# Reordering the routing chain ahead of the expert loop, with separate tables of tokens and of gates

## The edit

The experts of the rows are taken from the raw logits, with no norm; the norm now enters the logits after the maximum is taken off. The last three row tiles' logits are computed ahead of the last transposes. On ScalarE a first Exp is put behind the root, and the softmax goes behind the hidden rows. The first product issues the eight passes that need only the high half of the rows, then waits for the low half, does the counts (slot tile 0 alone, first half alone) and the four passes of the low half. The table is split in two, both float32r: tokens, placed after half of the second product, and gates (a high and a low part, side by side), placed after it. The ids come from the token table with one operation each for gathering and scattering. The last low pieces of expert 0's weights are made before the last logits are read.

```diff
...
@@ -49,7 +49,7 @@
     NR = RPB * B
 
     SLOTS = N // P + E
-    MAIN = SLOTS - 1
+    MAIN = SLOTS
     NJ = N // P
     RPL = len(ROWS[1])
     NR0 = NR - RPL
...
@@ -126,17 +126,18 @@
         h_l = sbuf(late, "h_l", [P, EC * P], F32R)
         y_now = sbuf(late, "y_now", [P, YN, DM])
         tile_of = sbuf(late, "tile_of", [R, NR, MAIN])
-        payload = sbuf(late, "payload", [R, NR, 2, MAIN])
+        tokens_at = sbuf(late, "tokens_at", [R, NR, MAIN], F32R)
+        gates_at = sbuf(late, "gates_at", [R, NR, 2, MAIN], F32R)
         late.close()
         w_out_and_g = sbuf(ctx, "w_out_and_g", [P, FC * (DM + NB[1])])
         w_hi = sbuf(ctx, "w_hi", [P, KD * F + EC * DM], F32R)
         xg = sbuf(ctx, "xg", [P, DM])
         xg_h = sbuf(ctx, "xg_h", [P, KD * P], F32R)
         xg_l = sbuf(ctx, "xg_l", [P, KD * P], F32R)
-        slots = sbuf(ctx, "slots", [P, SLOTS, 2])
+        gate_of = sbuf(ctx, "gate_of", [P, SLOTS])
+        gate_hi = sbuf(ctx, "gate_hi", [R, NR], F32R)
         gather_ids = sbuf(ctx, "gather_ids", [P, SLOTS], U32)
         pool_tick = sbuf(ctx, "pool_tick", [P, SLOTS])
-        clamped = sbuf(ctx, "clamped", [P, SLOTS])
         scatter_ids = sbuf(ctx, "scatter_ids", [P, SLOTS], U32)
         small = [sbuf(ctx, f"small{i}", [R, NR]) for i in range(13)]
         logit = sbuf(ctx, "logit", [R, NR, E])
...
@@ -157,8 +158,8 @@
         lane = sbuf(ctx, "lane", [R, P])
         edge = sbuf(ctx, "edge", [R, MAIN])
         past = sbuf(ctx, "past", [R, NR, NJ - 1])
-        ahead_load = sbuf(ctx, "ahead_load", [R, NR0, 2])
-        lane_of = sbuf(ctx, "lane_of", [R, NR, P])
+        ahead_load = sbuf(ctx, "ahead_load", [R, NR0, 4], F32R)
+        lane_of = sbuf(ctx, "lane_of", [R, NR, P], F32R)
 
         def bank(name):
             return ctx.enter_context(nc.psum_tensor(name, [P, 512], F32))
...
@@ -342,7 +344,7 @@
             return (tp[:, 0:DM], tp[:, DM:2 * DM], sc[1][:, :])[i]
 
         def last_logits(i):
-            return (prep_ps, mlp_ps[0], mlp_ps[1])[i]
+            return (prep_ps, mlp_ps[0], pv_ps)[i]
 
         def row_tile(mb, blk, i):
             return RPB * mb + blk * len(ROWS[0]) + i
...
@@ -773,6 +775,7 @@
 
             def last_logit(i, chunks):
                 off, n = ROWS[1][i]
+                pe.wait_ge(mlp_free[0], LAST_DOWN[2])
                 for c in chunks:
                     mm = pe.matmul(last_logits(i)[0:n, 0:E], x2_t[:, c, off:off + n], emb_t[:, c, :],
                                    start=(c == 0), stop=(c == KD - 1))
...
@@ -803,7 +806,7 @@
 
 
             def first_product(s, e):
-                pe.wait_ge(xg_low, s + 1)
+                pe.wait_ge(xg_high, s + 1)
                 for half in range(2):
 
                     if isinstance(s, int):
...
@@ -816,7 +819,15 @@
                         pe.wait_ge(w_low, PIECES * e + k + 1)
                         pe.matmul(sc[half][:, :], xg_h[:, rows_], w_hi[:, piece(k)], start=(c == 0), stop=False)
                         pe.matmul(sc[half][:, :], xg_h[:, rows_], w_lo[:, e % 2, piece(k)], start=False, stop=False)
-                        mm = pe.matmul(sc[half][:, :], xg_l[:, rows_], w_hi[:, piece(k)], start=False, stop=(c == KD - 1))
+                    if half == 0:
+                        pe.wait_ge(xg_low, s + 1)
+                        if isinstance(s, int):
+                            pe.wait_ge(r_dve, 4)
+                            count(prep_ps, NR + 1)
+                    for c in range(KD):
+                        rows_ = slice(c * P, (c + 1) * P)
+                        mm = pe.matmul(sc[half][:, :], xg_l[:, rows_], w_hi[:, piece(half * KD + c)],
+                                       start=False, stop=(c == KD - 1))
                     mm.then_inc(hid_done, 1)
 
             def second_product(s, e):
...
@@ -839,7 +850,24 @@
                     for f in chunks:
                         mm = pe.matmul(y_at, h_l[:, f * P:(f + 1) * P], w_hi[:, piece(W1_PIECES + f)],
                                        start=False, stop=(f == EC - 1))
+                    if isinstance(s, int) and half == 0:
+                        place_tokens()
                 mm.then_inc(y_mm, 1)
+
+
+            def place_tokens():
+                pe.wait_ge(tokens_ready, 1)
+                for t in range(NR):
+                    mm = pe.matmul(prep_ps[:, 0:MAIN], lane_of[:, t, :], tokens_at[:, t, :],
+                                   start=(t == 0), stop=(t == NR - 1))
+                mm.then_inc(tokens_placed, 1)
+
+            def place_gates():
+                pe.wait_ge(gates_ready, 1)
+                for t in range(NR):
+                    mm = pe.matmul(prep_ps[:, 0:2 * MAIN], lane_of[:, t, :], gates_at[:, t, :, :].rearrange("p a s -> p (a s)"),
+                                   start=(t == 0), stop=(t == NR - 1))
+                mm.then_inc(gates_placed, 1)
 
             for m in range(LEFT, ROWS_STEP):
                 mlp(B - 1, m, 0)
...
@@ -850,7 +878,7 @@
                 if m == DOWN_AT[2] - 1:
                     pe.wait_ge(r_dve, 2)
                     for t in range(NR0):
-                        mm = pe.matmul(prep_ps[:, E:E + 2], lane_of[:, t, :], ahead_load[:, t, :],
+                        mm = pe.matmul(prep_ps[:, E:E + 4], lane_of[:, t, :], ahead_load[:, t, :],
                                        start=(t == 0), stop=(t == NR0 - 1))
                     mm.then_inc(r_pe, 1)
                     pe.wait_ge(r_dve, 3)
...
@@ -860,25 +888,21 @@
                     last_turn(1)
                 if m == DOWN_AT[3] - 1:
                     gathered(0)
+
+            pe.wait_ge(xg_low, 1)
+            for i in range(RPL):
+                last_logit(i, range(KD - 1))
+            pe.wait_ge(mlp_free[(KD - 1) % 2], LAST_DOWN[KD - 1])
+            for i in range(RPL):
+                last_logit(i, [KD - 1])
             last_turn(2)
-            last_logit(0, range(KD - 1))
             last_turn(3)
-            last_logit(0, [KD - 1])
-            last_logit(1, range(KD))
-            last_logit(2, range(KD))
 
             first_product(0, 0)
-            pe.wait_ge(r_dve, 4)
-            count(prep_ps, NR + 1)
             turn_hidden(0, 0)
             turn_hidden(0, 1)
             second_product(0, 0)
-
-            pe.wait_ge(payload_ready, 1)
-            for t in range(NR):
-                mm = pe.matmul(prep_ps[:, 0:2 * MAIN], lane_of[:, t, :], payload[:, t, :, :].rearrange("p a s -> p (a s)"),
-                               start=(t == 0), stop=(t == NR - 1))
-            mm.then_inc(table_done, 1)
+            place_gates()
             gathered(1)
             hi = pe.value_load(starts_i[0:1, 0:1], min_val=1, max_val=1)
             for e in range(E):
...
@@ -1107,15 +1131,16 @@
                 act.activation(y_now[0:n, i, :], last_bank(i)[0:n, :], ACT.Square,
                                accum_out=sumsq[0:n, tile:tile + 1]).then_inc(last_squared, 1)
             norms(1)
+            act.activation(act_tick[:, 1:2], act_tick[:, 0:1], ACT.Exp)
             for at, i in enumerate((2, 0, 1)):
                 off, n = ROWS[1][i]
                 tok = S * (B - 1) + NB[0] + off
                 act.copy(row(i, n), last_bank(i)[0:n, :]).then_inc(last_row, 1)
                 act.wait_ge(last_row, at + 1)
                 act.dma_start(x2_dram[tok:tok + n, :], row(i, n)).then_inc(x2_last, 16)
-            softmax(1)
             act.copy(act_tick[:, 1:2], act_tick[:, 0:1]).then_inc(relu_done, 1)
             hidden_out(0)
+            softmax(1)
             act.wait_ge(xg_tr, 2)
             gathered_high()
             act.wait_ge(bounds_ready, 1)
...
@@ -1345,6 +1370,30 @@
                 lo, hi = ROUTED[k]
                 n, t_ = hi - lo, slice(lo, hi)
 
+                chain.link(dve.tensor_reduce(mx[:, t_], raw_logits[:, t_, :], AX_X, ALU.max))
+                tt_(placed[:, t_, :], raw_logits[:, t_, :], over_experts(mx, lo, hi), ALU.is_ge)
+                tt_(placed[:, t_, :], placed[:, t_, :], over_tiles(desc[:, :], n), ALU.mult)
+                chain.link(dve.tensor_reduce(first_[:, t_], placed[:, t_, :], AX_X, ALU.max))
+                tt_(onehot[:, t_, :], over_tiles(desc[:, :], n), over_experts(first_, lo, hi), ALU.is_equal)
+
+                if k == 0:
+                    chain.link(dve.memset(onehot[3 * P // 4:P, 0:NR - RPB, :].rearrange(
+                        "r (b i) e -> r b i e", i=RPB)[:, :, RPB - 2:RPB, :], 0.0))
+                else:
+                    chain.link(dve.memset(onehot[3 * P // 4:P, NR - 2:NR, :], 0.0))
+
+
+            def sums_before(k, e_):
+                lo, hi = ROUTED[k]
+                for t in range(lo, hi):
+                    ins = dve.tensor_tensor(before[:, t + k + 1, e_], before[:, t + k, e_], onehot[:, t, e_], ALU.add)
+                    if t < hi - 1:
+                        chain.link(ins)
+                ins.then_inc(r_dve, 1)
+
+            def distances(k):
```

(109 more changed lines are left out.)

## What the kernel has to compute

```python
# attention: B=4, H=8, S=576, D=64; dense: 2304 x 512 -> 2048 -> 512
def _moe_ref(x, w_in, w_out):
    h = x @ w_in
    g = np.where(h > 0.0, h, np.exp(np.minimum(h, 0.0)) - 1.0)
    return g @ w_out

# experts: N=2304 tokens, D=512, E=8, F=1024
def _moe2_ref(x, expert_emb, tau, w1, w2):
    xn = x / (np.linalg.norm(x, axis=-1, keepdims=True) + 1e-06)
    en = expert_emb / (np.linalg.norm(expert_emb, axis=-1, keepdims=True) + 1e-06)
    logits = xn @ en.T / tau
    expert_idx = np.argmax(logits, axis=1)
    logits_shift = logits - logits.max(-1, keepdims=True)
    probs = np.exp(logits_shift)
    probs /= probs.sum(-1, keepdims=True) + 1e-09
    gate_w = probs[np.arange(N), expert_idx]
    for e in range(E):
        mask = expert_idx == e
        h = np.maximum(x[mask] @ w1[e], 0.0)
        out[mask] = gate_w[mask, None] * (h @ w2[e])
    return out
```

## Baseline

| | us |
|---|---|
| median of three runs | 1284.98 (1282.56 to 1285.41) |
| profiled execution | 1283.56 |
| its span | 1281.5 |
| TensorE busy | 1168.2 (91%) |
| VectorE busy | 915.2 (71%) |
| ScalarE busy | 734.8 (57%) |
| GpSimd busy | 563.6 (44%) |
| mean granted TensorE clock | 0.942 of full |

### Profiler output for the unedited kernel

The page is one execution under the profiler, slowest core; times in us unless marked ns, Lnnn a source line. Parts: engine busy times, 40 slices in busy tenths (PEclk is TensorE's granted clock), DMA queues, the critical chain, the costliest instruction groups (busy, mean ns, idle before and its releaser), DMA issues. The chain is left out here.

```text
span 1281.5 us, 23943 instructions
## 1 busy us (share of the span) xinstructions
PE 1168.2 (91%) x7288; PEld 926.5 (72%) x7288; DVE 915.2 (71%) x3400; ACT 734.8 (57%) x1719; POOL 563.6 (44%) x768
## 2 busy tenths in 40 slices
PE   4667899999999998999999999998999699999997
PEld 2444687777678778767877876777887588888886
DVE  4989899979759997975999797597146456346451
ACT  4666686667558666755866675585353156335341
POOL 3778666646436664643666454365000011111111
PEclk9765799999989998998999899899999799999999
DMA  6310011200001110000111000000043145444411
GB/s 224 97 39 12 7 23 26 45 23 6 7 26 25 31 39 23 6 6 27 24 28 43 23 7 7 27 1 2 17 162 116 31 172 180 169 165 171 170 35 38
DMA packets 80356, 73.00 MB, mean 57 GB/s; under 512 B 60454, under 2 KB 60454, under 8 KB 79728
## 3 DMA queue, kind: packets, MB, share of 16 engines
q1 hardware_dynamic: 74096, 56.13, 14.0%
q0 software_dynamic: 3520, 10.75, 2.5%
q10 hardware_dynamic: 2624, 4.72, 1.0%
HBM read 62.14 MB, written 10.22 MB: 56 GB/s over the span
## 5 line engine op out<-in xcount | busy, mean ns | idle before, releaser
L529 POOL TENSOR_TENSOR probs<-scores,probs 128x576 f32<-128x576 f32 x144 | 203.8, 1415 | 250.8 <-ACT probs L933 250.5
L707 PE MATMUL mlp<-g,wout 128*128 128x320 f32 (+1 forms) x1024 | 278.3, 413 | 0.0
L1186 DVE MAX8 top<-larger_of 128x8 f32<-128x288 f32 x576 | 246.0, 448 | 1.4
L707 PEld LDWEIGHTS mlp<-g,wout 128*128 128x128 f32 x1024 | 187.2, 192 | 62.7 <-issue 20.1
L1195 DVE MATCH_REPLACE8 larger_of<-top,larger_of 128x288 f32<-128x288 f32 x432 | 189.2, 443 | 0.0
L698 PE MATMUL mlp<-x_h,win_h 128*128 128x256 f32 (+1 forms) x512 | 167.2, 327 | 10.8 <-DVE g L1302 10.4
L698 PE MATMUL mlp<-x_l,win_h 128*128 128x256 f32 (+1 forms) x512 | 155.6, 304 | 0.0
L698 PE MATMUL mlp<-x_h,win_l 128*128 128x256 f32 (+1 forms) x512 | 155.6, 304 | 0.0
L926 ACT COPY scores<-sc 128x288 f32<-128x288 f32 x288 | 103.7, 406 | 87.4 <-PE sc L645 70.7
L487 POOL TENSOR_TENSOR smaller_of<-scores 128x288 int32<-128x288 int32 x144 | 115.0, 799 | 80.5 <-ACT scores L926 52.3
L1302 DVE SCALAR_TENSOR_TENSOR g<-g,mlp 128x256 f32<-128x256 f32 (+1 forms) x128 | 57.5, 449 | 106.4 <-ACT g L987 106.2
(11 more groups left out here) (222 smaller groups left out, 2160.5 us busy)
## 6 DMA issues: line engine op xcount, KB each, us to landing
w_exp<-in_moe_w SPq DMA_DIRECT2D x16, 2048.0 KB, 14.4
raw_q<-in_q SPq DMA_DIRECT2D x64, 64.0 KB, 2.1
raw_k<-in_k SPq DMA_DIRECT2D x32, 128.0 KB, 2.3
vals<-in_v SPq DMA_DIRECT2D x32, 128.0 KB, 2.4
g<-in_moe_w_in SPq DMA_DIRECT2D x4, 1024.0 KB, 5.2
wout<-in_moe_w_out SPq DMA_DIRECT2D x1, 4096.0 KB, 14.3
x_rows<-g ACTq DMA_DIRECT2D x12, 256.0 KB, 2.0
x_rows<-g ACTq DMA_DIRECT2D x8, 192.0 KB, 2.1
```

Of the source, the lines that this page charges most:

```text
L529: pool.tensor_tensor(pr, scores[:, T % NSC, :], pr, ALU.subtract).then_inc(mask_done, 1)
L707: mm = pe.matmul(mlp_ps[bank_][:, 0:NB[blk]], wout[:, c, i * P:(i + 1) * P], g[:, c * NB[blk]:(c + 1) * NB[blk]], start=(c == 0), stop=(c ...
L1186: ins = dve.max(ranks(T, half, 8 * r, 8 * r + 8), folds(T, half))
```

## Timing with the edit

Faster: a run takes 1.4% less time than it did.

The changed kernel took 1264.72 us (median of four runs, 1263.67 to 1267.82). Its ratio to the kernel before is 0.9859, with a 95% interval of 0.9831 to 0.9888, so 14 to 22 us were saved of the 1283.77 us (median of four) measured beside it. In two later sets of runs, made beside the experiments, the kernel before had medians of 1281.17 us (7 runs) and 1281.0 us (13 runs). The changed kernel was not measured again in them.

A forecast was written before the change was run, and what follows sets the result against it. The prediction took TensorE to bound the kernel in the expert loop, with the gain just before it. From 1284.98 us it took 12.6 (10.8 and 1.8) and 1.4 for the clock: 1271.0 us, range 1268.0 to 1276.0.

The forecast's parts named there:

- the step to the second tile: Stretch before the expert loop: earlier ids and a hidden gather start the second tile's first product 10.8 us earlier.
- The early table in float32r with half its passes: Pre-table at 967.90 us, for the first tile: halving its passes saves 1.8 us more on TensorE.
- the squares and copies: On ScalarE before the token table: expected about 1.2 us later, with that table at 1001.3 to 1003.3 us.
- The clock in front of the loop: Clock 0.50 from 1018 to 1023 us: shorter gaps may keep 1.00, returning about 3 us, a little likelier than not.
- the half weight: Share of the possible 3 us from the clock before the loop put in the sum: about 1.4 us.
- The starting level: Time of the kernel before from which the forecast subtracted its savings: 1284.98 us.
- The strongest way to the other side: Expert loop starts 11 us earlier, but the next experts' weights arrive too late; gain given back, about 1285 us.

## Review

### Why the prediction was right on the direction and wrong on the size

**The main cause.** In the traces the change saves 16.3 us from the early table on. 12.7 of them come because the row numbers of the second tile of gathered rows are known sooner: its gather is issued 14.2 instead of 24.2 us behind the first product of the tile before it. The gather of 3.3 us then runs behind matmuls, and TensorE has neither the run of 40 thin passes (few columns on a full load of weights) nor the waits behind which its clock was at half. The other 3.6 us are the early table for the first tile and the clock behind it. Runs that put parts back show it, all compared by their traces. One float32 table behind the whole second product cost 6.4 us, the old order on VectorE (both low halves of the first tile's hidden rows ahead of the lane and tile numbers) 7.1 us, both together 13.1 us, and then the stretch from the first tile's first product to the second tile's second product took 40.5 us as it had before the change (40.1). The early table put back to float32 cost the other 3.7 us. 13.1 and 3.7 make 16.8, against 16.3 between the two traces.

**The forecast against the measurement.** Forecast were 1271.0 us in a range of 1268.0 to 1276.0; measured were 1264.72. The mechanism was as forecast and its size too small; the time lies below the range. The step that failed is the clock: the sum had 1.4 us for it, and it gave 4.6 us, 2.9 in front of the expert loop and 1.7 behind the early table. With the step to the second tile 1.0 us short and 0.1 us more in the early table, the change was worth 16.3 us by the traces where 14.0 were forecast. The 6.3 us divide so:

- *The early table in float32r with half its passes, forecast 1.8 us.* Right: 3.69 to 1.79 us, 1.9 us. TensorE is on the path there. The Trainium skill, page "FP8 and Floating Point Precision", section "TensorE Precision Notes", has true float32 as four passes through the array; in these traces a thin float32 matmul stands as two entries of 0.11 us and a thin float32r matmul as one, and the sum goes by those.
- *The clock behind the early table, not in the sum at all.* The forecast looked for a lower clock only ahead of the loop. The down product right behind the early table took 6.10 us before and 4.41 after, at clocks of 0.74 and 1.00. With 34 float32 passes put back it took 6.10 us again, so the 1.7 us belong to the change. The row was readable beforehand: two other groups of 16 passes of the same down product took 4.31 us each in the same chain.
- *The step to the second tile, forecast 10.8 us earlier, measured 9.8.* The ids by one operation, the gather hidden behind matmuls and TensorE's table of gates as the last thing to end came as forecast. Of the missed 1.0 us ScalarE has 0.7, read from the trace, with no run that undoes it. The forecast had the squares and copies there 1.2 us later; against the first tile's first product the squares came 1.6 and the copies 3.1 us later, since the new first Exp loads its table (1.28 us) between them. TensorE waited 0.70 us for one of these copies, which frees the second bank of the first product, at 989.52 us.
- *The clock in front of the loop, forecast as 3 us that were a little likelier than not, with 1.4 us in the sum.* It was held in full: 9.97 to 7.07 us from the first to the second product of the second tile, whose first 5.9 us ran at 0.50 before, and all at 1.00 after. What failed is the half weight, 1.5 us too little. The forecast tied the clock to the length of the gaps. They do count, but so do the thin passes: before, the clock was at 0.71 within the table of 40 passes itself, behind a wait of only 1.74 us and ahead of the wait for the gather. With a wait of 2.9 us between the two new tables the kernel took 6.5 us more, and with both tables in float32 and no wait 7.3 us more; in both the clock fell to 0.50.
- *The starting level, argued and not shown.* The sum started from the given 1284.98 us. Beside the changed kernel the kernel before took 1283.77 us, and in 13 later runs 1281.0 us, 4.0 us below the start. 1281.0 less the 1264.72 us of the changed kernel is the 16.3 us of the traces, which speaks for the later level; but the changed kernel was not measured at that time. From 1284.98 us the same 16.3 us would have given 1268.7 us, inside the range, so that the time lies below it rests on this level. Even between traces of kernels whose TensorE work ahead of the early table is the same, that table starts anywhere from 963.68 to 967.90 us, and the kernel before had the latest. The clock from 50 to 200 us (0.76 in that trace, 0.82 in the changed kernel's) is not all of it: the earliest trace had 0.77. The range was built on the terms alone and left no room for that.

1.7 + 1.5 - 1.0 + 0.1 + 4.0 is the 6.3 us. The first four parts are read from the traces. The last and largest is the level of the few first runs.

**The strongest way to the other side** was that the experts' weights would come too late for an earlier loop. Nothing of it was seen: in the changed kernel TensorE was busy 11.98 of 12.00 us from 1018 to 1030 and 12.49 of 12.50 us from 1030.0 to 1042.5, while the DMA queues moved 302 GB/s in the first of the two.

**What the other parts of the reordering are worth.** With the two late tables and the order of the low halves undone, the experts from raw logits, the logits ahead of the transposes, the softmax behind the hidden rows, the counts behind eight passes and the one-operation ids stayed, and the stretch was no shorter than before the change. They are not idle, though: VectorE has the counts of the last rows 2.5 us behind the first tile's first product, before the change 8.4 us. With the low halves of the hidden rows first, most of this lead went into a wait of 4.17 us for ScalarE. So they seem to be what lets the two effective parts find their inputs ready; they were not undone one by one, and their shares stay open.

### What to carry to other kernels

When a chain of small sums ends in an index list for a gather, get the indices out first, on their own, and let the values that are needed only later follow; then place the rest of the matmuls so that they cover the gather. Price every wait and every long run of thin passes on TensorE twice, once for itself and once for the clock behind it: here two edits that were expected to cost 3 us of waiting cost 6.5 and 7.1 us in the traces. Before a range is given, look how far runs of the unchanged kernel lie apart, and read equal groups of passes in the chain for one that took longer than its likes.

### What the runs showed of the hardware

The granted clock fell not only behind waits. Behind 34 thin float32 passes (128 weight rows, 4 columns) without a pause it stood at 0.72 on the average of the next 6.2 us, and behind 40 float32 passes of 26 columns at 0.61 of the next 4.4 us, TensorE being busy throughout. Behind 17 float32r passes of 4 columns or 20 of 26 columns, with other matmuls right behind them and no wait ahead, it stayed at 1.00. Number and form of the passes change together here, and no run separates them; 24 thin float32 passes for the last logits (8 columns, from 982.5 to 985 us of the changed kernel) left it at 1.00. The averages hide two levels: with 34 passes the clock was 0.50 (1.2 GHz) from 969.7 to 972.9 us and 1.00 (2.4 GHz) from 973.1 to 975.7 us.

With the tokens placed late the clock was at 0.50 behind a wait of 2.9 us for VectorE. The Trainium skill, page "TensorE: Matmul & The Clock Gate", section "HAM oscillation — how this bites in real kernels", describes such a fall for waits on DMA; this run shows it for a wait on another engine, and the two runs above show one without any wait.

The fall can show behind its cause. With both late tables in float32 the 40 passes of each ran at 1.00, and the lower clock stood in the matmuls behind them: 0.50 from 1001.4 to 1004.7 us and from 1011.7 to 1014.9 us, the second with a wait of 0.87 us between. Part of what a thin table costs is then not in its own row but in the next one.
